# Shorter attention units, other tile addresses, other load order, and finer steps in a three-part kernel

## What was changed

A unit has 8 visits: the sums of k and v of the unit before, and its product of q and state, are made in the first two visits of the next one. The first two product sets of scores and v are both made in visit 2. The opening now holds 18 visits instead of 20, and the first block of layers 16 slots a tile instead of 20. Of the w3 products, 11 instead of 8 come after the visits of the opening. The large tiles begin at multiples of 512 bytes. The first load of keys and decays is made in two halves, with q between them; other loads change places, wc 0 and 1 are loaded from tile 0 on. The splitting of x2 goes by thirds, the splitting of wc by VectorE comes one step later, the last step counts each third of the output as ready, and the copy of a waits for a alone.

```diff
 WC = 2 * DK * P
 X3 = 16
-
-W3_AT = [0, 0, 0, 0] + [3, 4] * 8
-W_IN_AT = {9: 0, 11: 1, 13: 2, 15: 3, 17: 4, 18: 5}
-SLOTS = [0, 2, 3, 5, 6, 7, 9, 10, 12, 13, 15, 16, 17, 19, 20, 22, 23, 24, 26, 27]
-SPLIT_AT = (9, 14)
+LINE = 512
+
+EARLY = 2 * VISITS + 2
+W3_AT = [0, 0, 0, 2] + [4, 4, 4, 3] * 3 + [3, 3]
+W_IN_AT = {8: 0, 10: 1, 12: 2, 14: 3, 16: 4, 17: 5}
+SLOTS = [0, 1, 3, 5, 7, 9, 10, 12, 14, 16, 18, 19, 21, 23, 25, 26]
+SPLIT_AT = (8, 14)
+X2_AT = (5, 6, 7)
+FIN = F2 - 1 + DK
+KV = SLOT
 
...
@@ -80,9 +85,12 @@
             where, base[0] = base[0], base[0] + size
         return nc.alloc_sbuf_tensor_at(name, shape, dt, offset=where), where
 
-    ident, _ = at("ident", [P, P])
     alpha_sb, _ = at("alpha_sb", [P, F1])
     masks_sb, _ = at("masks_sb", [P, MASKED, HALF], U8)
+    chunk_prod = [at(f"chunk_products{r}", [P, CHUNKS, PAIRS])[0] for r in range(2)]
+    first_sb, _ = at("first_v_and_k", [P, PAIRS, HD + 1])
+    base[0] = (base[0] + LINE - 1) // LINE * LINE
+    ident, _ = at("ident", [P, P])
     stage = [at(f"stage{r}", [P, STAGE])[0] for r in range(2)]
 
...
-            load_kb(0)
+            sp.dma_start(kb_sb[0:ROWS, 0, :], kb[0, :, 0:WIDTH]).then_inc(s_k0, 16)
             load_q(0)
+            sp.dma_start(kb_sb[0:ROWS, 1, :], kb[0, :, WIDTH:2 * WIDTH]).then_inc(s_kb, 16)
             sp.dma_start(masks_sb[:, :, :].rearrange("p a b -> p (a b)"), masks).then_inc(s_masks, 16)
...
             sp.dma_start(ident[:, :], identity).then_inc(s_const, 16)
             sp.dma_start(alpha_sb[:, :], alpha).then_inc(s_const, 16)
+            load_w3(1)
             load_first(0)
             load_v_rows(0)
-            load_w3(1)
+            load_kb(1)
             load_q(1)
-            load_kb(1)
             load_w3(2)
+            load_v_low(1)
             load_w_in(0)
             load_w_in(1)
-            load_v_low(1)
             load_w3(3)
...
-            load_v_rows(2)
-            move_last_pair(1)
+            load_w_out(2)
+            load_w_out(3)
             store_wp(6)
             store_wp(7)
-            n_out = 2
             for i in range(TILES - 1):
                 for u in (2 * i + 2, 2 * i + 3):
                     if u + 1 < UNITS:
+                        load_kb(u + 1)
+                    if u % 2 == 0:
+                        if i:
+                            store_x2(i - 1)
+                    else:
+                        move_last_pair(u - 1)
+                    if u + 1 < UNITS:
                         load_q(u + 1)
-                        load_kb(u + 1)
                     if third(u) == 1 and u + 2 < UNITS:
                         load_first(u // THIRDS + 1)
-                    if i and u % 2 == 0:
-                        store_x2(i - 1)
                     if i == 0:
-                        for _ in range(3):
-                            load_w_out(n_out)
-                            n_out += 1
+                        load_w_out(4 if u % 2 == 0 else 7)
                     if u + 1 < UNITS:
                         load_v_low(u + 1)
+                    if i == 0 and u % 2 == 0:
+                        load_w_out(5)
+                    if u + 1 < UNITS:
                         load_v_high(u + 1)
+                    if i == 0 and u % 2 == 0:
+                        load_w_out(6)
+                    if u + 1 < UNITS:
                         load_v_rows(u + 1)
-                    move_last_pair(u)
-            load_wc(0)
-            load_wc(1)
+                if i == 0:
+                    load_wc(0)
+                    load_wc(1)
+                move_last_pair(2 * i + 3)
+            load_x2(0)
+            load_wc(2)
+            load_wc(3)
             store_x2(TILES - 2)
-            load_x2(0)
-            for n in range(2, F2):
+            for n in range(4, F2):
                 load_wc(n)
             for m in range(F2):
                 load_wp(m)
...
+        def attention_pe(pe, u, k):
+            if k == 0 and u:
+                k_v_product(pe, u - 1)
+            if k == 1 and u:
+                q_state(pe, u - 1, 1)
+            if k < LEVELS and u < UNITS:
+                score_product(pe, u, k)
+            if k == 0 and u:
+                q_state(pe, u - 1, 0)
+            if k == 2:
+                scores_v(pe, u, 0)
+            if k >= 2:
+                scores_v(pe, u, k - 1)
+            if k == LEVELS:
+                k_transposes(pe, u)
 
         def pe_program(pe):
...
@@ -612,7 +657,7 @@
                     for k in range(DK):
                         mm = three_passes(pe, o[f % 2], [x[:, f, w, k, :] for x in (wc_hi, wc_lo)],
                                           [x[i % 2][:, k, :] for x in (x_hi, x_lo)], k == 0, k == DK - 1)
-                mm.then_inc(s_b, 1)
+                    mm.then_inc(s_b if w else s_a, 1)
 
             def out_block(i, f):
                 n = F2 * i + f
@@ -628,11 +673,12 @@
                             pe.wait_ge(s_x2, DK * (TILES - 1) + m + 1)
                     mm = three_passes(pe, acc_bank[m], [w[:, f, P * m:P * (m + 1)] for w in (wo_hi, wo_lo)],
                                       [x[f % 2][:, :] for x in (ab_hi, ab_lo)], f == 0, f == F2 - 1)
-                mm.then_inc(s_fin, 1)
+                    if f == F2 - 1 or m == DK - 1:
+                        mm.then_inc(s_fin, 1)
 
             done = 0
-            for s in range(2 * PIECES):
...
+                   .then_inc(s_st, 1)
+            if k == 0 and u:
+                last_u, n = u - 1, state_steps(u - 1)
+                new = [sc[0:ROWS, x, KV:KV + PAIRS * HD].rearrange("p (a d) -> p a d", a=PAIRS) for x in range(CHUNKS)]
+                dve.wait_ge(s_ktv, u)
+                if u < UNITS:
+                    dve.wait_ge(s_rect, LEVELS * u + 1)
+                dve.wait_ge(s_st, n + 1)
+                dve.tensor_tensor(state_mid[0:ROWS, :, :], state_mid[0:ROWS, :, :], new[0], ALU.add).then_inc(s_st, 1)
+                if carries(last_u):
+                    held = state_in[u % 2][0:ROWS, :, :]
+                    dve.wait_ge(s_st, n + 2)
+                    dve.tensor_tensor(held, state_mid[0:ROWS, :, :], chunk_decay(last_u, 1), ALU.mult).then_inc(s_st, 1)
+                    dve.wait_ge(s_st, n + 3)
+                    dve.tensor_tensor(held, held, new[1], ALU.add).then_inc(s_st, 1)
 
...
-                    if i == TILES - 1:
-                        if f < F2:
-                            split_wc(f)
+                    if i == TILES - 1 and f:
+                        if f <= F2:
+                            split_wc(f - 1)
                         else:
-                            split_wp(f - F2)
-                        if f == 4:
-                            split_x2(0)
+                            split_wp(f - 1 - F2)
+                        if f - 1 in X2_AT:
+                            split_x2(0, X2_AT.index(f - 1))
...
                                       ALU.subtract).then_inc(s_ablo, 1)
-                    if f == F2 // 2 and i < TILES - 1:
-                        split_x2(i + 1)
+                    if 2 <= f < 2 + DK and i < TILES - 1:
+                        split_x2(i + 1, f - 2)
...
+                    act.wait_ge(s_fin, FIN * i + F2 + m)
                     act.copy(out_sb[i % 2][:, m, :], acc_bank[m]).then_inc(s_oc, 1)
 
             k_right(act, 0, 0)
...
 
             for i in range(TILES):
                 for f in range(F2):
                     n = F2 * i + f
-                    act.wait_ge(s_b, n + 1)
...
```

More of the change, by code:

```diff
@@ L258, in three_passes, with used, visits_in @@
             return pe.matmul(o, w[1], x[0], start=False, stop=last)
-        def pieces_in(i, n):
+        def used(n):
+            return FIN * (n // F2) + (n % F2 + 1 if n % F2 < F2 - 1 else FIN)
+        def visits_in(i, n):
             if i >= TILES - 1 or n not in SLOTS:
                 return []
-            t = SLOTS.index(n)
-            return [(2 * i + 2 + t // PIECES, t % PIECES)]
+            return [divmod(EARLY + 2 * VISITS * i + SLOTS.index(n), VISITS)]
         def k_update_waits(eng, u, l):
-            if l == 0:
+            if l == 0 and u == 0:
+                eng.wait_ge(s_k0, 16)
+            elif l == 0:
                 eng.wait_ge(s_kb, 16 * (u + 1))
-                if u:
-                    eng.wait_ge(s_tr, transposed(u))
+                eng.wait_ge(s_tr, transposed(u))
             else:
@@ L468, in sp_program, with score_product @@
             sp.wait_ge(s_x2o, 16 * DK * TILES)
[L472 to L476, removed]
+        def score_product(pe, u, l):
+            if l == 0:
+                pe.wait_ge(s_q[u % 2], 16 * (u // 2 + 1))
+                if u:
                     pe.wait_ge(s_kb, 16 * (u + 1))
-                    if u:
-                        pe.wait_ge(s_st, state_steps(u))
-                else:
[L481 to L490, removed]
-                    for par in range(2):
[L492 to L542, removed]
@@ new lines, in score_product @@
```

(170 more changed lines are left out.)

89 lines of the change are left out of this document (32 added, 57 removed).

## The program it belongs to

```python
for t in range(S):
    state = alpha[:, :, t, :, None] * state + np.einsum('bhd,bhe->bhde', k[:, :, t], v[:, :, t])
    y[:, :, t] = np.einsum('bhd,bhde->bhe', q[:, :, t], state)
x = y.transpose(0, 2, 1, 3).reshape(B * S, H * D)      # 3072 x 384
h = x @ w_in                                           # 3072 x 2048
g = np.maximum(h, 0.0) + alpha * np.minimum(h, 0.0)
x = g @ w_out                                          # 3072 x 384
a = x @ w1
b = x @ w2
h = a * b @ w3                                         # w3 @ w_out is made once, beforehand
return h @ w_out
```

## Baseline

| what | before |
| --- | --- |
| time, median of 3 (lowest, highest) | 939.41 us (937.86, 939.68) |
| the profiled execution's own time | 937.24 us |
| its span | 935.1 us |
| TensorE busy, matmul | 898.5 us (96%), 9312 instructions |
| TensorE busy, weight load | 698.9 us (75%) |
| VectorE busy | 406.8 us (44%) |
| ScalarE busy | 264.7 us (28%) |
| GpSimd busy | 300.9 us (32%) |
| chain that ended last | TensorE 82%, VectorE 5%, DMA 5%, SyncE's queue 3%, ScalarE 3% |
| TensorE between 160 and 560 us | 396.5 of 400 us busy |
| load of k and decays, q | 896 KB, 448 KB each |

### One profiled run, no edit

The page is one execution under the profiler, slowest core; times in us unless marked ns, Lnnn a source line. Parts: engine busy times, 40 slices in busy tenths (PEclk is TensorE's granted clock), DMA queues, the critical chain, the costliest instruction groups (busy, mean ns, idle before and its releaser), DMA issues.

```text
span 935.1 us, 21489 instructions
## 1 busy us (share of the span) xinstructions
PE 898.5 (96%) x9312; PEld 698.9 (75%) x9312; DVE 406.8 (44%) x534; ACT 264.7 (28%) x449; POOL 300.9 (32%) x296
## 2 busy tenths in 40 slices
PE   5998899999999999999999997999999999999997
PEld 4555677777777777777777775787888888888885
DVE  3244656565636554645565545652322232223121
ACT  2333232323223322322323232212222222222212
POOL 5342555455546554655455422320000000000000
PEclk9999899999999999999999999999999999999999
DMA  9675332233123312231221023210100202020000
GB/s 315 198 241 192 114 103 90 67 113 94 53 71 102 111 61 70 82 107 61 81 73 45 2 72 119 85 34 34 33 35 1 68 1 67 1 68 1 34 0 34
DMA packets 26093, 73.29 MB, mean 78 GB/s; under 512 B 3920, under 2 KB 7696, under 8 KB 24656
## 3 DMA queue, kind: packets, MB, share of 16 engines
q1 hardware_dynamic: 26000, 71.92, 24.1%
HBM read 59.72 MB, written 11.01 MB: 76 GB/s over the span
## 4 chain that ended last, share of the span: by engine, by line
PE 82%; DVE 5%; DMA 5%; SPq 3%; ACT 3%; issue 2%; ACTq 0%; DVEq 0%
PE bank L256 14%; PE bank L257 12%; PE bank L258 12%; PE more_score_banks L256 7%; PE more_score_banks L257 6%; PE more_score_banks L258 6%; PE score_banks L498 5%; PE bank L520 4%; PE score_banks L257 4%; PE score_banks L256 4%; PE score_banks L258 3%; SPq L357 2%; PE bank L571 2%; PE bank L555 1%; DVE g L757 1%
## 5 line engine op out<-in xcount | busy, mean ns | idle before, releaser
L856 POOL TENSOR_TENSOR g_lo<-g,g_hi 128x512 fp32r<-128x512 f32 x96 | 124.1, 1293 | 235.9 <-ACT g_hi L952 235.9
L952 ACT CAST g_hi<-g 128x512 fp32r<-128x512 f32 x96 | 59.6, 621 | 323.1 <-DVE g L759 317.1
L757 DVE TENSOR_SCALAR g<-bank,alpha_sb 128x512 f32<-128x512 f32 x96 | 71.9, 749 | 144.5 <-PE bank L258 143.6
L256 PE MATMUL bank<-x_hi,w_in_hi 128*128 128x512 f32 x288 | 120.9, 420 | 12.4 <-DVE g L759 10.7
L813 POOL TENSOR_TENSOR k_decayed<-k_decayed,products 112x512 f32<-112x512 f32 x72 | 98.2, 1364 | 68.1 <-PE score_banks L498 60.1
L796 DVE TENSOR_TENSOR ab<-a_sb,bank 128x512 f32<-128x512 f32 x48 | 33.0, 687 | 191.4 <-ACT a_sb L1016 191.4
L258 PE MATMUL bank<-x_hi,w_in_lo 128*128 128x512 f32 x288 | 114.2, 396 | 0.0
L257 PE MATMUL bank<-x_lo,w_in_hi 128*128 128x512 f32 x288 | 113.9, 395 | 0.0
L677 DVE TENSOR_TENSOR q<-q,products 112x512 f32<-112x512 f32 x72 | 69.7, 968 | 51.0 <-PE score_banks L498 43.1
L1016 ACT COPY a_sb<-score_banks 128x512 f32<-128x512 f32 x48 | 28.2, 588 | 184.9 <-PE bank L258 184.9
L256 PE MATMUL more_score_banks<-g_hi,w_out_hi 128*128 128x512 f32 x192 | 80.5, 419 | 0.0
(11 more groups left out here) (95 smaller groups left out, 1574.3 us busy)
## 6 DMA issues: line engine op xcount, KB each, us to landing
k_and_decay<-k_and_decay_columns SPq DMA_DIRECT2D x12, 896.0 KB, 5.7
v_sets_sb<-v_sets SPq DMA_DIRECT2D x12, 768.0 KB, 4.5
v_sets_sb<-v_sets SPq DMA_DIRECT2D x12, 576.0 KB, 3.8
q<-q_columns SPq DMA_DIRECT2D x12, 448.0 KB, 3.9
v_rows_sb<-v_rows SPq DMA_DIRECT2D x12, 384.0 KB, 3.1
first_mlp_out<-x_out SPq DMA_DIRECT2D x18, 256.0 KB, 2.4
x_lo<-first_mlp_out SPq DMA_DIRECT2D x6, 768.0 KB, 4.7
out<-out_sb SPq DMA_DIRECT2D x18, 256.0 KB, 2.2
```

The lines of the kernel that those rows point to most:

```text
L256: pe.matmul(o, w[0], x[0], start=first, stop=False)
L757: dve.tensor_scalar(t, h_bank[:, :], 0.0, alpha_sb[:, f:f + 1], ALU.min, ALU.mult).then_inc(s_neg, 1)
L856: pool.tensor_tensor(g_lo[n % RING][:, :], g[n % 2][:, :], g_hi[n % RING][:, :].bitcast(F32), ALU.subtract).then_inc(s_glo, 1)
L952: act.copy(g_hi[n % RING][:, :], g[n % 2][:, :]).then_inc(s_ghi, 1)
```

## Expected

The prediction took TensorE, busy for 96% of the span, to bound the kernel. Its terms summed to 12.5 us, so 927 us; the one-in-four chance for the addresses moved this to 926 us, between 913 and 937.

## Timing with the edit

The edit saved 4.2% of the run time.

The changed kernel takes 900.68 us, median of 4 (899.94 to 901.44), against 939.54 us (937.86 to 942.08): a ratio of 0.9584 with a 95% interval of 0.956 to 0.9608.

What follows compares the result with a forecast made beforehand.

Steps and rivals of the forecast that it cites:

- the sum: Whole kernel: the forecast gains of bursts, waits, opening and end added up, 12.5 us, so 927 us; new addresses not included.
- the tiles' new addresses: Large multiplications, 0.23 to 0.24 us each: 0.005 us less would give 15 us over 3024; one chance in four.
- The price of a burst: First MLP's stretch: 20 fewer bursts, after each the first large multiplication holds 0.33 us, usually 0.24; about 2 us gained.
- The waits for g: VectorE splits wc or x2 before the next g; early wc loads, a later split and x2 by thirds win 5 us.
- The opening: Before the first block: q behind less data gains about 2 us; w3 products filling masked-score and x_lo waits, 2 us.
- The end: Last 35.1 us, TensorE idle for 5.3: copying the last output thirds one by one saves 1.5 us.
- The rival, slower by denser visits: Attention units: four VectorE state steps before the next g cost 2 us per unit, 951 us; slower had chance 0.08.

## Afterwards

### Why the prediction was wrong

The direction was right, the size was not: 926 us (913 to 937) was forecast, 900.68 measured against 939.54 before. The measured outcome has three main causes of 7 to 9.5 us each: the loads and splits that no longer hold back g (the leaky step of h, which the next products need) in tile 5, the tile without attention (9.5 us where 5 were forecast), the tiles' addresses (9.0 us, left out of the sum) and fewer bursts of small products (6.8 us, an estimate from the price measured, 2 forecast). The first two were undone one by one and together; together they cost 19.3 us. With the third they make 25 to 26 of the 39 us. The rest is read from the traces alone: mainly idle time and slow clock gone from tile 0, idle time gone from tiles 1 to 3, and a shorter end.

**The step that failed most: the tiles' new addresses were not in the sum.** A fall of 0.005 us for each of all 3024 large multiplications was given one chance in four, and moved the forecast by 1 us. What came was a fall of 0.0062 us, in the last stage's 1296 alone. With the addresses alone undone the changed kernel took 909.63 us instead of 900.68, and with them alone done the kernel before took 931.32 instead of 938.88. In the last stage the distance between large multiplications fell from 232.9 to 226.7 ns at a granted clock of 1.00 in both, 8.0 us over 1296 of them. Tiles 1 to 5 took the same time with either set of addresses, to 0.2 us. The trace of the kernel before already held a sign of it: its first block ran the same shape at 226.7 ns between 600 and 620 us, its last stage at 232.9 between 700 and 800, a gap of 6 ns at a granted clock of 1.00 with TensorE busy throughout. The forecast did not set the two side by side. Why addresses do this, and why in the last stage alone, stays open.

**The price of a burst, mis-sized by more than three.** The forecast said that 20 fewer interruptions save 0.1 us each, the delay of the first large multiplication after one. With 30 bursts added and no product added (some products of scores and v, or of q and state, came one large block later), the kernel took 910.79 us, 0.34 us a burst. In one case read from the two traces, two bursts cost 0.23 us more than one for the same small products, besides a second late return of 0.11 us. For the 20 that the change removes this is 6.8 us instead of 2, as an estimate: the units of 10 visits were not put back. The stretches to the copies of tiles 1 to 3 gained 7.7 us: by this price their 12 fewer bursts give 4.1, TensorE's idle time in them fell from 2.6 to 0.1 us (waits for g, 1.9 us, most of it), and 1.1 us are not assigned.

**The waits for g, mis-sized.** The forecast gave 5 us for wc (the weights of the last stage) loaded early, VectorE's split of them one step later and x2 by thirds, as VectorE's splitting stood before the next g. That place in VectorE's program was right: with that order alone undone the kernel took 910.16 us, 9.5 us more, and 8.6 of it in tile 5. But the longest of these waits, 3.3 us, was not VectorE's work: the split took 0.96 us, and VectorE had stood idle for 5.35 us ahead of it until the load of wc had landed. And the forecast counted part of the idle time only: TensorE's wait for g fell from 10.7 to 0.5 us over the whole kernel, 5.5 us of that in tile 5. After the 3.3 us gap TensorE's clock also fell, to 0.57 of the full one for 4 us, in which 11 matmuls were made where 17 to 18 fit at 0.227 us; that is 1.5 us which appear in the rows as busy time.

**The opening: 4 us forecast, 0.1 measured.** The first h (the first product of the first block) began at 86.08 us instead of 86.21. The forecast gave 2 us for q, loaded behind half of the keys and decays instead of all of them, and 2 us for the waits for masked scores and for x_lo (the low half of x), filled by more w3 products. The load of q was awaited 1.1 us less, but the decays now come after q, and VectorE's first update of q needs them: it began at 8.55 us instead of 9.19, only 0.6 us earlier. What q had won was lost again at the next scores, which began 0.8 us later than before. TensorE before, then after:

```profile
7.99 1.13 PE L498 MATMUL score_banks<-q,k_and_decay 48*64 48x64 f32 x32 [7.99 <-DMA q<-q_columns]
9.94 1.13 PE L498 MATMUL more_score_banks<-q,k_decayed 48*64 48x64 f32 x32 [0.81 <-DVE q L677]
```

```profile
6.94 1.13 PE L524 MATMUL score_banks<-q,k_and_decay 48*64 48x64 f32 x32 [6.94 <-DMA q<-q_columns]
10.71 1.13 PE L524 MATMUL more_score_banks<-q,k_decayed 48*64 48x64 f32 x32 [2.64 <-issue]
```

In the first 20 us TensorE made 220 multiplications instead of 289, and was busy for 6.4 us instead of 9.2. From 20 to 80 us it made up for it, 59.8 us busy instead of 56.6. None of the 3.7 us of waits for masked scores lay in the opening: 3.0 us were in tile 0, where 2.7 remain, and the rest in later tiles. The wait for x_lo ahead of the first h stayed at 1.8 us, so the added w3 products did not fill it. Against that, the opening now also makes the scores of the first two visits of the third unit: 1232 multiplications before the first h instead of 1168. The stretch to the copy of tile 4, which no longer holds the first scores of a next unit, has 1025 instead of 1155 and became 4.5 us shorter, so part of what the opening saved shows up there. This shift was not tried by itself.

**Tile 0, not in the sum.** It gained 5.1 us, read from the traces alone. TensorE idled for 3.2 us in it instead of 6.4: a wait for masked scores at 96.5 us fell from 3.0 to 1.8, and in place of one of 2.1 us for a g that stood behind a load of w_out there is one of 0.9 us for masked scores (between 135 and 150 us TensorE is busy for 12.94 of 15 us before and 14.08 after). From 90 to 110 us the granted clock was 0.80 and then 0.86 before, 0.83 and then 1.00 after.

**The end: as forecast.** 1.5 us were forecast for copying the last output by thirds; from the start of the last multiplication to the end of the span it takes 3.6 us (896.03 to 899.6) instead of 5.0 (930.16 to 935.1), 1.4 us less. This too is read from the traces; no run undid it alone.

**The rival, slower by denser visits, did not occur.** The fear was that four state steps of VectorE before the next g cost 2 us of waiting per unit. From 160 to 560 us TensorE is busy for 399.9 of 400 us, where it was 396.5, so they delayed nothing there.

### What to carry to other kernels

Compare the start-to-start distance of the same large multiplication between stages of one trace: where it differs at the same granted clock and with no idle time, other start addresses are worth a run. Look at what an engine that goes through its program in order waits for ahead of the work on the critical path, a load above all. Count a wait of TensorE with the slow clock that may follow it, and small products with the overlap that they lose when they are spread over more bursts. When a stage is bound by one engine at 99% busy, its gains lie in the busy time, which the list of waits doesn't show.

### What the runs showed of the hardware

The start address of tiles within a partition changed the pace of 128x128 by 128x512 multiplications by 2.7% (232.9 against 226.7 ns) in one stage, where wc began 64 bytes past a multiple of 512 and the other tiles 160 bytes past one. It changed nothing in another stage, whose tiles all began 160 bytes past one (226.7 ns). With wc on multiples of 512 bytes and the other large tiles 160 bytes past them, the products with wc stood 234.0 ns apart. Those with w_out stood 226.8 ns apart, against 232.0 with wc 64 bytes past, though their own operands were 160 bytes past a multiple both times. Which property of the addresses counts, and whether a smaller step than 512 bytes would do, was not tried.

After a wait of TensorE of 3.3 us in one kernel and 2.9 us in another, the granted clock of the next 4 us was 0.57, and 11 such multiplications were made in them.
